# Turning an expert's hidden sums with VectorE's 32x32 block transposes instead of TensorE's

**Profile.** The page is one execution under the profiler, slowest core; times in us unless marked ns, Lnnn a source line. Parts: engine busy times, 40 slices in busy tenths (PEclk is TensorE's granted clock), DMA queues, the critical chain, the costliest instruction groups (busy, mean ns, idle before and its releaser), DMA issues.

```text
span 999.2 us, 21674 instructions
## 1 busy us (share of the span) xinstructions
PE 990.3 (99%) x5854; PEld 854.5 (86%) x5855; DVE 403.2 (40%) x803; ACT 424.7 (43%) x727; POOL 204.7 (20%) x198
## 2 busy tenths in 40 slices
PE   9999999999999999999999999999999999999997
PEld 8889998998998998989888888888888888888886
DVE  3666632433433424446563222242366364222222
ACT  2247755555555555567522222232365453222221
POOL 4540000020110200200343222222222232222222
PEclk9999999999999999999999999999999999999999
DMA  9963440000000000053216222243266452212211
GB/s 304 298 221 127 153 174 1 1 32 1 1 32 0 0 31 0 32 191 127 86 52 221 67 63 63 68 159 118 88 242 249 136 178 61 74 55 63 63 44 35
DMA packets 48379, 97.66 MB, mean 98 GB/s; under 512 B 19389, under 2 KB 24893, under 8 KB 44224
## 3 DMA queue, kind: packets, MB, share of 16 engines
q1 hardware_dynamic: 25536, 68.59, 19.9%
q0 software_dynamic: 10992, 27.84, 8.9%
q10 hardware_dynamic: 11808, 0.68, 0.8%
HBM read 81.31 MB, written 20.37 MB: 102 GB/s over the span
## 4 chain that ended last, share of the span: by engine, by line
PE 97%; issue 1%; DVE 1%; ACTq 0%; ACT 0%; DMA 0%; DVEq 0%; POOL 0%; POOLq 0%
PE bank L822 28%; PE bank L824 28%; PE bank L823 28%; PE bank L968 3%; PE bank L719 2%; PE bank L914 2%; PE bank L730 2%; PE bank L745 1%; PE bank L872 1%; PE bank L782 1%; PE bank L700 1%; PE bank L879 0%; DMA square<-c_sq 0%; DVE sco L1356 0%; PE bank L685 0%
## 5 line engine op out<-in xcount | busy, mean ns | idle before, releaser
L822 PE MATMUL bank<-ew,xgT_hi 128*128 (+1 forms) x328 | 131.5, 401 | 0.0
L822 PE MATMUL bank<-xs_hi,mw 128*128 128x384 f32 x384 | 129.9, 338 | 0.0
L824 PE MATMUL bank<-xs_hi,mw 128*128 128x384 f32 x384 | 129.5, 337 | 0.0
L823 PE MATMUL bank<-xs_lo,mw 128*128 128x384 f32 x384 | 129.0, 336 | 0.0
L822 PE MATMUL bank<-ew,hT_hi 128*128 (+1 forms) x320 | 128.3, 401 | 0.2 <-DVE hT_lo L1638 0.2
L824 PE MATMUL bank<-ew,xgT_lo 128*128 (+1 forms) x328 | 128.1, 391 | 0.0
L823 PE MATMUL bank<-ew,xgT_hi 128*128 (+1 forms) x328 | 127.9, 390 | 0.0
L824 PE MATMUL bank<-ew,hT_lo 128*128 (+1 forms) x320 | 125.1, 391 | 0.0
L823 PE MATMUL bank<-ew,hT_hi 128*128 (+1 forms) x320 | 124.9, 390 | 0.0
L822 PE MATMUL bank<-mw,g_hi 128*128 128x512 f32 x288 | 114.6, 398 | 0.0
L824 PE MATMUL bank<-mw,g_lo 128*128 128x512 f32 x288 | 113.7, 395 | 0.0
(11 more groups left out here) (229 smaller groups left out, 1694.7 us busy)
## 6 DMA issues: line engine op xcount, KB each, us to landing
raw<-w_ex SPq DMA_DIRECT2D x32, 1024.0 KB, 4.8
stage<-w_ff SPq DMA_DIRECT2D x16, 512.0 KB, 3.3
out<-blank SPq DMA_DIRECT2D x3, 1536.0 KB, 11.2
x_rows<-x2sb SPq DMA_DIRECT2D x6, 768.0 KB, 3.6
kbuf<-kN SPq DMA_DIRECT2D x16, 256.0 KB, 5.2
vbuf<-vN SPq DMA_DIRECT2D x16, 256.0 KB, 6.0
qbuf<-qT SPq DMA_DIRECT2D x15, 256.0 KB, 5.6
kTd<-kT SPq DMA_DIRECT2D x9, 256.0 KB, 7.0
```

What stands on the lines that cost most here:

```text
L822: pe.matmul(o, a_hi, b_hi, start=first, stop=False)
L823: pe.matmul(o, a_hi, b_lo, start=False, stop=False)
L824: return pe.matmul(o, a_lo, b_hi, start=False, stop=last)
```

**Timings so far.**

- time, median of 3: 1000.92 us (1000.12 to 1001.21)
- span of the profiled execution: 999.2 us
- PE busy: 990.3 us, 99%
- DVE busy: 403.2 us, 40%
- ACT busy: 424.7 us, 43%
- PE busy from 560 to 940 us: 379.78 of 380 us, granted clock 1.00
- DVE busy from 560 to 940 us: 136.33 of 380 us
- DVE's split of the hidden sums, L1638: 80 of 684 ns
- TensorE's transposes of them, L968: 328

**Task.**

```python
x  = retention(q, k, v)                     # 2304 tokens x 512
h  = x @ w_in                               # 512 x 2048
x  = (relu(h) + log1p(exp(-abs(h)))) @ w_out
logits = x @ w_gate + log1p(exp(x @ w_noise)) * noise
top2, top2_w = two largest of 8, softmax over the two
for e in range(8):                          # the expert stage
    for k in range(2):
        mask = top2[:, k] == e
        h = np.maximum(x[mask] @ w1[e], 0)  # 512 x 1024
        out[mask] += top2_w[mask, k, None] * (h @ w2[e])   # 1024 x 512
```

**Change tried.** For most tiles, the relu on ScalarE and the eight transposes on TensorE are gone. VectorE reads the sums in PSUM and writes them to `turned_h` in SBUF in 16 instructions, each turning eight 32x32 blocks from one group of 32 partitions (tokens) to another group of 32 partitions (features). The relu is done in the splits: ScalarE's high part is a Relu of `turned_h`, VectorE's low part a maximum with 0 and a subtraction. The features come out in another order than before, so w2's rows are permuted on the host (by_quadrant). The next expert_in waits for hT_made, which VectorE now raises at its last block. Tiles 0, 1 and the last one or two keep `hid` and TensorE's transposes, with the same new feature order.

```diff
+def by_quadrant(w):
+
+    return w.reshape(E, QUADS, FT2, BLOCK, D).transpose(0, 2, 1, 3, 4).reshape(E, F2, D)
...
+        turned_h, a = place("turned_h", [P, FT2, P], F32, R_C - FT2 * P * 4 - FT2 * P * 2)
+        assert a <= R_C
+        hid_feat = hid[:, :].rearrange("p (m b j) -> p b m j", m=FT2, b=QUADS)
...
+        m1_feat = [m[:, :].rearrange("p (b m j) -> p b m j", b=QUADS // 2, m=FT2) for m in m1_ps]
...
-            def expert_in(g, s, e, par):
+            def expert_in(g, s, e, par, own=0):
 
                 pe.wait_ge(w_lo_done[0], e * 2 + 2)
                 pe.wait_ge(xgT_lo_done, g + 1)
-                at_least(pe, relu_done, g)
+                if own:
+                    pe.wait_ge(relu_done, own)
+                else:
+                    pe.wait_ge(hT_made, g)
                 expert_in_part(s, par, 0, range(KT))
                 expert_in_part(s, par, 1, range(KT)).then_inc(m1_done, 1)
 
-            def hidden_transpose(g):
-                pe.wait_ge(relu_done, g + 1)
+            def hidden_transpose(g, own):
+                pe.wait_ge(relu_done, own)
                 at_least(pe, hT_lo_done, g * 2)
                 for k in range(FT2):
                     last = pe.transpose(hT_ps[k // 4][:, k % 4, :], hid[:, k * P:(k + 1) * P], ident)
@@ -986,12 +1000,11 @@
                     expert_out_part(g, e, par, range(FT2), h_hi, h_lo).then_inc(m2_done, 1)
                 else:
                     expert_out_part(g, e, par, range(FT2 // 2), h_hi, h_lo)
-                    hidden_transpose(between)
+                    hidden_transpose(between, 3)
                     expert_out_part(g, e, par, range(FT2 // 2, FT2), h_hi, h_lo).then_inc(m2_done, 1)
 
             def step(i, s, this, after):
                 g = 2 * i + s
-                hidden_transpose(g)
                 expert_in(g + 1, 1 - s, *after)
                 tile_transpose(g + 2, s, i + 2)
                 expert_out(g, *this)
...
             def relu(g):
                 act.wait_ge(m1_done, g + 1)
-                at_least(act, hT_made, g)
-                nc.scalar.activation(hid[:, 0:512], m1_ps[0], ACT.Relu)
-                nc.scalar.activation(hid[:, 512:1024], m1_ps[1], ACT.Relu).then_inc(relu_done, 1)
+                act.wait_ge(hT_made, g)
+                nc.scalar.activation(hid_feat[:, 0:QUADS // 2], m1_feat[0], ACT.Relu)
+                nc.scalar.activation(hid_feat[:, QUADS // 2:QUADS], m1_feat[1], ACT.Relu).then_inc(relu_done, 1)
...
+            def split_turned(g):
+
+                act.wait_ge(hT_made, g + 1)
+                at_least(act, m2_done, g)
+                for k in range(2):
+                    nc.scalar.activation(hT_hi[:, 4 * k:4 * k + 4, :], turned_h[:, 4 * k:4 * k + 4, :], ACT.Relu
+                                         ).then_inc(hT_hi_done, 1)
...
-            def next_tile(i, s):
+            def next_tile(i, s, end=False):
                 g = 2 * i + s
-                relu(g + 1)
+                if end:
+                    relu(g + 1)
                 split_weights(g, 1)
 
                 alone(act, sent_y[1 - s], (i + s) * 16)
                 load_meta(act, meta_y, 1 - s, g + 1, ld_my[1 - s])
 
-            def step(i, s):
+            def step(i, s, end=False):
 
                 g = 2 * i + s
                 alone(act, got_x[s], i * 16 + 32)
                 load_meta(act, meta_x, s, g + 4, ld_mx[s])
-                split_hidden(g, g)
+                split_turned(g)
                 split_weights(g + 1, 0)
                 split_tile(g + 2, s)
-                next_tile(i, s)
+                next_tile(i, s, end)
...
+            def turn_hidden(g):
+
+                dve.wait_ge(hT_lo_done, 2 * g)
+                dve.wait_ge(m1_done, g + 1)
+                for b in range(QUADS):
+                    for a in range(QUADS):
+                        last = dve.transpose(turned_h[b * BLOCK:(b + 1) * BLOCK, :, a * BLOCK:(a + 1) * BLOCK],
+                                             m1_feat[b // 2][a * BLOCK:(a + 1) * BLOCK, b % 2, :, :])
+                last.then_inc(hT_made, 1)
+
+            def split_turned(g):
+                for k in range(2):
+                    dve.wait_ge(hT_hi_done, 2 * g + k + 1)
+                    dve.scalar_tensor_tensor(hT_lo[:, 4 * k:4 * k + 4, :], turned_h[:, 4 * k:4 * k + 4, :], 0.0,
+                                             as32(hT_hi[:, 4 * k:4 * k + 4, :]), ALU.max, ALU.subtract
+                                             ).then_inc(hT_lo_done, 1)
...
-                split_hidden(g)
+                split_turned(g)
                 split_weights(g + 1, 0)
                 split_tile(g + 2, s)
+                if not end:
+                    turn_hidden(g + 1)
                 split_weights(g, 1)
                 if end:
                     split_hidden(g + 1, hE_hi, [t[:, :, :] for t in hE_lo])
...
-            for w in (moe2_w1, moe2_w2)], axis=1).reshape(4 * E, P, QUARTER)),
+            for w in (moe2_w1, by_quadrant(moe2_w2))], axis=1).reshape(4 * E, P, QUARTER)),
```

More of the change, by code:

```diff
@@ L60 @@
 PAD_TOKEN = N
+BLOCK = 32
+QUADS = P // BLOCK
 TURNED = (1, 2, 3)
@@ L1030, in _ @@
             expert_in_part(1, 0, 0, range(KT)).then_inc(in_half, 1)
-            hidden_transpose(0)
+            hidden_transpose(0, 1)
             gate_ranks(LAST)
@@ L1035, in _ @@
             expert_out(0, 0, 0)
-            hidden_transpose(1)
+            hidden_transpose(1, 2)
             pe.wait_ge(w_lo_done[0], 2)
@@ L1065, in _ @@
             third = slot_of(2 * prior + 2)
-            hidden_transpose(2 * prior + 1)
             expert_in(2 * prior + 2, 0, *third)
@@ L1072, in _ @@
             with pe.If(two):
-                expert_in(2 * prior + 3, 1, *fourth)
-                hidden_transpose(2 * prior + 3)
+                expert_in(2 * prior + 3, 1, *fourth, own=3)
+                hidden_transpose(2 * prior + 3, 4)
             e, par = third
@@ L1289, in relu_low @@
                 at_least(act, hT_made, g)
-                nc.scalar.activation(hid[:, 0:512], m1_ps[0], ACT.Relu).then_inc(relu_half, 1)
+                nc.scalar.activation(hid_feat[:, 0:QUADS // 2], m1_feat[0], ACT.Relu).then_inc(relu_half, 1)
             def relu_high(g):
@@ L1321, in _ @@
             split_hidden(1, 1)
-            relu(2)
             act.wait_ge(rec_sent, 16 * 2 * TJ * NCH)
@@ L1333, in _ @@
             act.wait_ge(tab2_done, 1)
-            with act.Fori(1, pair) as i:
+            prior = entry(act, T_PRIOR, 0, PAIR_LOW - 1, PAIR_HIGH - 1)
+            with act.Fori(1, prior) as i:
                 for s in range(2):
                     step(i, s)
+            step(prior, 0)
+            step(prior, 1, True)
             split_hidden(2 * pair, None, hE_hi)
@@ L1340, in _ @@
                 split_weights(2 * pair + 1, 0)
-                next_tile(pair, 0)
+                next_tile(pair, 0, True)
                 split_hidden(2 * pair + 1, 2 * pair)
@@ L1793, in _ @@
             split_second(0, 1)
+            turn_hidden(2)
             split_tile(3, 1)
```

**Predicted.** TensorE, never resting in the expert stage, was taken as the bound; the turning would lengthen its cycle by 1.05 us over 37 tiles, 39 us, plus 14 us for weight subtractions: 53 us slower, 1054 us, 80% range 1030 to 1090.

**Effect.** Slower: a run takes 15.7% more time than it did.

The changed kernel takes 1158.92 us (median of 4, 1155.55 to 1160.04) against 1000.59 us of the kernel before, measured beside it: ratio 1.1575, 95% interval 1.1554 to 1.1596, or 158 us more. The time lies above the predicted range.

The account below looks back on a forecast made before the run.

Parts of the forecast that it names:

- The saving: TensorE in the expert stage: eight transposes fewer in 38 of 41 tiles take 0.79 us a tile, 30 us, off the path.
- The loop: First product of expert_in to freed sums: turning starts near 7.5 us in, after the gathered tile's split; cycle 13.3 us, 39 us more.
- The price of a block transpose: VectorE's 16 block transposes a tile: 427 ns alone, about 350 each back to back, 5.6 us in all.
- The clock: TensorE's new pauses: a fall of the granted clock would add to the loss; no size given.
- The weight splits: VectorE: about half of 24 weight subtractions of 2.3 us stand ahead of the turning, 1 us or more late: 14 us.
- 427 ns a transpose: Case without overlap between VectorE's block transposes: the turning takes 6.8 us and the loss passes 95 us.
- The strongest way to the other side: Back-to-back transposes at no more than 250 ns: turning 4.0 us, cycle 11.6, time about 980 us; chance of faster 0.09.

**Why the prediction was right in its direction and wrong in its size.**

The main cause: TensorE may overwrite a tile's sums only when VectorE has turned all of them, and the 16 block transposes take 7.32 us, one after another, on that path. With four 128-partition transposes in their place (1.43 us, features mixed up) the kernel took 977.3 us instead of 1158.9. Over 36 tile cycles, 594.2 us where there had been 441.0, the longer loop cost 99.7 us, products at a lower clock 46.9 and weight splits ahead of the turning 6.3.

**The saving.** The forecast was that taking eight transposes from TensorE is worth 0.79 us a tile. With the four wide transposes TensorE hardly waited, and the cycle was 11.38 us against 12.25 before: 0.87. Nearly right.

**The loop.** The forecast was that the turning would start 7.5 us after expert_in's first product (the product with w1), behind the transposes and the split of the tile gathered for the step after. It started at 7.47 us. With the turning moved ahead of that split the clean cycle, one without slow products or weight splits, fell from 15.0 to 14.0 us and the kernel to 1102.8 us, so its place on the path was read rightly too.

**The price of a block transpose: the step that failed first.** The prediction took 350 ns, 427 for an instruction alone less the 78 by which, in the kernel before, one VectorE subtraction started before the other had ended. The duration was nearly right, 445 ns. The overlap was not there: the starts lay 458 ns apart, and the turning took 7.32 us and not 5.6. That is 1.7 us a tile, 63 us over 37 tiles. The pair that gave the 78 ns read and wrote all 128 partitions both times. Here every instruction reads another group of 32 partitions than the one in front of it. Plain copies of this shape did no better (433 ns apart, 1133.5 us), and 128-partition transposes lay 341 ns apart. The 16 narrow ones, kept within their own partitions and ordered four in a row on the same ones, took 5.85 us, with 1073.8 us for the kernel; in an order that changed partitions each time they took 7.32 us and 1158.4 us again. The Trainium skill, "VectorE: DVE Perf Modes", section "Two Vector instructions with no wait between them", says that an instruction whose input or output starts in another group of 32 partitions than the last one's is held until all earlier ones have finished. These runs agree: where the group changed, a narrow transpose started 13 ns behind the end of the one in front, and where it did not, 64 to 69 ns before that end.

**The clock: the step that failed second, named but given no price.** The prediction said that a fall of the granted clock in TensorE's pauses would add to the loss, and left it out of the sum. After 28 of the 37 waits for the turning, 27 of them within the 36 cycles, the first eight or so products (12 to 14 in three cycles) ran at 1.2 GHz, and an otherwise clean cycle was 16.65 us and not 15.0. Together the products took 46.9 us longer. Filling TensorE's pause of 3.4 us with 13 unused matmuls, so that 0.4 us were left, brought all undisturbed cycles to 15.0 us, the granted clock from 0.951 to 0.994, and the kernel to 1120.7 us. The Trainium skill, "TensorE: Matmul & The Clock Gate", section "HAM oscillation", tells of a loop in which TensorE waits for a transfer in every turn and starts each turn at half rate. The trace agrees for a wait on VectorE, though not in every turn.

**The weight splits.** The forecast was that weight subtractions ahead of the turning would cost 14 us. They delayed it by 6.3 us in the 36 cycles, under half of that. With the pause filled, where hardly a slow start was left, it was 12.7 us.

The sum with the measured terms: 1054 + 63 + 47 - 8 = 1156 us, 3 us from the measured time. The prediction itself said that 427 ns a transpose would pass 95 us of loss, which is past 1095 us; its range ended at 1090 and held not even that case, let alone the clock on top. The strongest way to the other side that it named, 250 ns a transpose, needed even more overlap than there is between wide ones, and its 980 us left out most of the 14 us that the forecast itself had set for weight splits.

**What to carry to other kernels.**

Work that moves from a full engine to an idle one pays only if it stays shorter than the time until its output, or the buffer that it holds, is wanted: here 5.6 us of products with w1, 1.9 us until VectorE could start, 7.3 us of turning and 0.25 us until TensorE went on made a loop of 15.0 us, where TensorE's own work for a tile is 11.4 us. That replaced 0.87 us of matmuls, though VectorE had been busy for 136 of 380 us of the expert stage before. Price a row of VectorE instructions from a pair of the same kind: many small ones that hop between groups of 32 partitions cost their full duration each, and ordering them by partition or making them wider gives back about 117 ns apiece at 256 columns (458 against 341). In this kernel that is no cure as it stands: its 16 instructions are the 16 different pairs of a group read and a group written, so no order repeats a pair, and the ordered and the wide ones that were run leave features on wrong partitions. Keeping the group read and changing only the group written was not run, and neither was a second pair of banks for the sums, which by the order of the waits would let TensorE go on during the turning. Where TensorE was never idle before, add the clock to any wait that a change brings: a pause is paid for twice.

**What the runs showed of the hardware that was not expected.**

- Narrowness itself costs no time: a transpose of 32x256 lasts some 404 ns when the one in front used the same 32 partitions, as one of 128x256 does (406), and some 445 ns when it did not. A narrow copy that hops lasts 420 ns.
- The clock fell after short pauses too, only more seldom. Of undisturbed waits of expert_in: 22 of 31 at 3.4 us (the change), 16 of 32 at 3.0 us (plain copies), 5 of 28 at 2.4 us (the turning ahead of the gathered tile's split), 3 of 28 at 1.9 us (the ordered narrow transposes), none of 27 at 0.4 us (the filled pause).
- A slow start delays the tile's whole chain: the turning waits for the products with w1, so eight of them at half rate cost 1.6 us, in a kernel in which TensorE waits 3.4 us a tile.
